# A routed kernel on one core: the second routing round counted between the token turns, the last filler found on all partitions, the filled expert's steps interleaved

## The chip, the cores and the metric

The kernel runs on one core of one Trainium2 chip. The metric is device time in microseconds (us) of one execution; three runs of the kernel before gave 656.56, 657.23 and 657.38 us, median 657.23. The core has a matrix engine (PE, its weight loads shown as PEld), a vector engine (DVE), a scalar engine (ACT), GpSimd (POOL) and a queue engine that mostly starts DMAs (SP). Each works through its own instructions in the order written; they wait for one another by semaphores.

## The reference

Three stages follow one another:

- Windowed attention with sinks: 2 batches, 8 heads, 768 positions, head size 64. Each query sees the 4 first keys and the 128 keys up to its own. The output is 1536 tokens of 512 columns.
- A routed expert layer. `logits = x @ w_gate` has 8 columns. All 1536 x 8 pairs are gone through in falling order of their logit; a token goes to the first expert that it meets with room left, and an expert takes at most `cap` = 192 tokens. So each expert is filled with exactly 192 tokens. `out[mask] = relu(x[mask] @ w1[e]) @ w2[e]`, with 1024 hidden columns.
- A dense layer over all tokens: `h = x @ w_in` (2048 columns), `g = max(h, 0) + alpha * min(h, 0)`, `g @ w_out`.

## The kernel before, in words

**Attention** fills the first 113 us. It leaves the token rows in DRAM (`x_rows`) and the gate logits in SBUF as 128 partitions x 12 tiles x 8 experts.

**Routing in rounds.** The greedy assignment is done in eight rounds (0 to 7), each of which fills one expert. A round r goes so:

1. `wanted_key(r)` and `wanted(r)` on DVE: each free token's best logit among the experts not yet full (`key`), and which expert that is (`want`).
2. The 1536 keys are laid out along a row on every partition (`rank_row`). In rounds 0 and 1 PE does it (`rows`, line 1304: the key column broadcast as the weights, the identity as the moving operand, 12 products of two passes each) and ACT copies three banks of 512 (`copy_row`). From round 2 on the keys are turned (`turn_keys`), stored to DRAM and loaded back on all partitions (`store_keys`, `load_row` on ACT's queue).
3. `compare(r, c)` on DVE for each of 12 columns c: which tokens rank before those of column c (`beats`, `ties`; three buffers, so column c waits until column c - 3 is counted). `count(r, c)` on PE (lines 1323 and 1325, 13 small matmuls) adds this up in PSUM: how many tokens before each one want each expert.
4. `fillers(r)` on DVE finds, per partition, the rank of the token that fills an expert first (`part_max`). `across(r)` on PE (line 1331) turns this column into a row on one partition, `first_filler(r)` on DVE (line 924) takes its minimum `top` on that partition, and `spread(r)` on PE (line 1336) multiplies it onto all partitions in PSUM.
5. `assign(r)` on DVE (from line 929): all tokens up to that rank go where they want. `before_and_loads(r)` on PE counts each expert's load and each token's place in it.
6. `close_expert(r)` and `slots(r)` on DVE (lines 951 to 974): which expert is now full, its number for the loads of its weights (`expert_known`), and each of its tokens' slot. Nearly every step is followed by a wait for itself (`chain.after`).
7. `picks(r)` on DVE (line 979): 12 comparisons, one per tile, in halves of six. `pick_tokens(r)` on PE (line 1355) waits for both halves and runs 24 one-column matmuls: one set of rows after the other, 12 tiles each. `token_numbers(r)` on DVE (line 992) copies the result to `tok_next` in two pieces and reports once.
8. `gather(r)` on POOL (line 551): two indirect DMAs fetch the expert's 192 rows from `x_rows` to `x_g`. SP loads the expert's `w1` in halves of 1 MB as soon as its number is known, and its `w2` (2 MB) when the gathers are in.

**Experts.** `turn_tokens(r)` on PE (line 1377) turns the gathered rows in two pieces, ACT copies each to `x_gt`. Then 12 products: `product(r, 0..7)` (line 1399, 8 passes of 192 columns each) with relu on ACT, and `product(r, 8..11)` (line 1408, 16 passes each), copied as `y_hi` by ACT and its rest `y_lo` by DVE (`y_rest`).

**Dense layer.** After two experts, 384 tokens go through `ffn(j)`: 16 steps of `up` (line 1495, 12 passes of 384 columns) and `down` (line 1506, 9 passes of 512).

**What sets the order.** PE's order is written out by hand. Round 0 stands alone before the experts; PE fills its waits there with `keep_clock(n)` (line 1170, matmuls of zeros of 512 columns). Round 1 runs beside expert 0, round 2 beside expert 1, rounds 3, 5 and 7 beside an ffn or the next expert, and so on: `routing_beside_expert(r, done)` is called after each product (and at half of products 8 to 11) and puts `count`, `across`, `spread`, `before_and_loads`, `pick_tokens` at fixed points; `routing_after_up` and `routing_beside_ffn` do so in the dense layer. DVE's order (`experts(j)`, `routing_beside_ffn`) is written out to match.

Round 1 before: two columns are counted after each of products 0 to 3 and one after each of 4 to 7, `across` stands in the middle of product 8, `spread` after it, `before_and_loads` in the middle of product 9, `pick_tokens` in the middle of product 11.

## Time and profile before

| | |
|---|---|
| median of three runs | 657.23 us |
| the profiled execution | 656.8 us |
| its span (first to last instruction) | 655.1 us |
| mean granted TensorE clock | 0.994 of full |
| PE busy | 630.3 us (96%) |
| DVE busy | 420.1 us (64%) |
| ACT busy | 299.6 us (46%) |
| first product of expert 0 starts | 150.73 us |

Times inside the trace are counted from the start of the span. Busy time is not the same as need: an engine with 64% may still set the end of one stretch. The fillers of `keep_clock` count as busy PE time. PEclk is the clock granted to the matrix engine as a share of full speed, which is 2.4 GHz; 0.50 is its lower level, 1.2 GHz.

### The profile page before, as it was taken

How to read it: one execution, taken by the hardware profiler on the slowest of the kernel's cores; microseconds unless marked ns; L12 is line 12 of the kernel's file. 1: busy time of each engine (PE TensorE's matmuls, PEld its weight loads, DVE VectorE, ACT ScalarE, POOL GpSimd, SP SyncE). 2: the span in 40 equal slices, each digit the busy share in tenths (PEclk: the TensorE clock that was granted, in tenths of full speed). 3: DMA queues.
4: the chain of work that ended last, by engine and by line, in shares of the span. 5: the costliest groups of instructions: out<-in, count | busy, mean ns of one | idle time of the engine just before them, and what ended most of it. 6: DMA issues, size and time to landing. Idle time of an engine off the chain costs nothing.

```text
span 655.1 us, 12913 instructions
## 1 busy us (share of the span) xinstructions
PE 630.3 (96%) x4964; PEld 557.6 (85%) x4964; DVE 420.1 (64%) x1147; ACT 299.6 (46%) x704; POOL 197.7 (30%) x210
## 2 busy tenths in 40 slices
PE   7799999889999999999999999999999999999995
PEld 4688898558979998889998888899999889999994
DVE  8688887977567778945559798447587420035551
ACT  5778783111122665532326555312365642346652
POOL 5888870010001342221113421211124410123222
PEclk9999999989999999999999999999999999999998
DMA  8377755443260234016203410370035700000001
GB/s 256 142 258 262 262 186 181 158 154 131 103 228 2 89 114 129 2 50 219 111 1 130 138 64 2 105 274 2 1 130 182 247 29 25 1 0 2 1 1 49
DMA packets 31286, 72.37 MB, mean 110 GB/s; under 512 B 2941, under 2 KB 3001, under 8 KB 31225
## 3 DMA queue, kind: packets, MB, share of 16 engines
q1 hardware_dynamic: 27232, 60.69, 26.8%
q0 software_dynamic: 2048, 6.29, 3.3%
q10 hardware_dynamic: 1944, 4.56, 2.1%
q8 instruction: 40, 0.66, 0.4%
q14 instruction: 22, 0.17, 0.1%
HBM read 65.22 MB, written 6.32 MB: 109 GB/s over the span
## 4 chain that ended last, share of the span: by engine, by line
PE 81%; DVE 5%; ACT 1%; POOL 1%; DMA 1%; issue 0%; POOLq 0%; ACTq 0%; DVEq 0%
PE bank L1495 21%; PE bank L1506 20%; PE bank L1408 13%; PE bank L1399 13%; PE bank L1323 3%; DVE beats L882 3%; PE bank L1242 2%; PE bank L1206 1%; PE bank L1188 1%; PE bank L1377 1%; PE bank L1355 1%; PE bank L1263 1%; PE bank L1304 1%; PE bank L1170 1%; DVE ties L891 1%; DMA x_g<-x_rows,tok_next 1%
## 5 line engine op out<-in xcount | busy, mean ns | idle before, releaser
L559 POOL TENSOR_TENSOR wi_lo<-w_in,wi_hi 128x512 fp32r<-128x512 f32 x64 | 85.9, 1346 | 278.6 <-ACT wi_hi L685 278.6
L882 DVE TENSOR_SCALAR beats<-rank_row,key 128x512 bf16<-128x512 f32 (+11 forms) x173 | 107.1, 642 | 18.4 <-PE bank L1325 18.4
L1506 PE MATMUL bank<-wo_hi,g_lo 128*128 128x512 f32 x192 | 76.0, 396 | 0.0
L1506 PE MATMUL bank<-wo_lo,g_hi 128*128 128x512 f32 x192 | 75.7, 394 | 0.0
L1506 PE MATMUL bank<-wo_hi,g_hi 128*128 128x512 f32 x192 | 75.4, 393 | 0.0
L1152 DVE SCALAR_TENSOR_TENSOR g<-bank,g_neg 128x384 f32<-128x384 f32 x64 | 35.5, 554 | 57.9 <-ACT g_neg L738 57.6
L736 ACT ACTIVATE g_neg<-bank 128x384 f32<-128x384 f32 x64 | 31.4, 491 | 78.9 <-PE bank L1495 78.9
L1495 PE MATMUL bank<-y_hi,wi_hi 128*128 128x384 f32 x256 | 58.5, 350 | 0.3 <-DVE g L1152 0.3
L619 ACT ACTIVATE prob<-neg_s,neg_max 128x260 f32<-128x260 f32 x96 | 48.9, 511 | 18.8 <-DVE neg_max L795 17.4
L711 ACT ACTIVATE h_t<-bank 128x192 f32<-128x192 f32 x64 | 21.1, 330 | 77.6 <-PE bank L1399 75.7
L1495 PE MATMUL bank<-y_hi,wi_lo 128*128 128x384 f32 x256 | 55.3, 337 | 0.0
L1495 PE MATMUL bank<-y_lo,wi_hi 128*128 128x384 f32 x256 | 54.7, 334 | 0.0
L1142 DVE TENSOR_TENSOR g_lo<-g,g_hi 128x384 fp32r<-128x384 f32 x64 | 44.7, 699 | 14.7 <-ACT g_hi L743 14.5
L1008 DVE TENSOR_TENSOR y_lo<-bank,y_hi 128x192 fp32r<-128x192 f32 x32 | 11.2, 351 | 58.6 <-ACT y_hi L722 58.5
L1495 PEld LDWEIGHTS bank<-y_hi,wi_hi 128*128 128x128 f32 x256 | 43.9, 188 | 5.0 <-issue 0.7
L1408 PE MATMUL bank<-h_t,w_b 128*128 128x192 f32 x256 | 47.7, 334 | 0.0
L1323 PEld LDWEIGHTS bank<-want,beats 128*128 128x128 bf16 x1008 | 34.1, 96 | 14.9 <-DVE beats L882 6.3
L551 POOL DMA_INDIRECT x_g<-x_rows,tok_next x16 | 18.4, 1152 | 93.6 <-DVE tok_next L992 91.2
L1495 PEld LDWEIGHTS bank<-y_hi,wi_lo 128*128 128x128 f32 x256 | 46.3, 188 | 0.0
L722 ACT CAST y_hi<-bank 128x192 fp32r<-128x192 f32 x32 | 10.2, 318 | 78.6 <-PE bank L1408 78.6
L1399 PE MATMUL bank<-x_gt,w_a 128*128 128x192 f32 x256 | 45.5, 331 | 0.6 <-ACT x_gt L701 0.6
L1399 PE MATMUL bank<-x_gt,w_b 128*128 128x192 f32 x256 | 45.3, 330 | 0.7 <-ACT x_gt L701 0.7
(163 smaller groups left out, 1377.2 us busy)
## 6 DMA issues: line engine op xcount, KB each, us to landing
w_a<-moe_w SPq DMA_DIRECT2D x8, 1024.0 KB, 7.3
w_a<-moe_w SPq DMA_DIRECT2D x4, 2048.0 KB, 8.9
w_b<-moe_w SPq DMA_DIRECT2D x8, 1024.0 KB, 5.1
w_b<-moe_w SPq DMA_DIRECT2D x4, 2048.0 KB, 8.8
k_raw<-k_t SPq DMA_DIRECT2D x11, 512.0 KB, 4.9
q_raw<-q_t SPq DMA_DIRECT2D x11, 512.0 KB, 4.0
w_in<-moe_w_in SPq DMA_DIRECT2D x8, 512.0 KB, 5.1
w_out<-moe_w_out SPq DMA_DIRECT2D x8, 512.0 KB, 5.5
```

Source lines behind the costliest of these rows:

```text
L559: nc.gpsimd.tensor_tensor(out=wi_lo[:, f % 2, :, :], in0=w_in[:, :, f * P:(f + 1) * P], in1=wi_hi[:, f % 2, :, :].bitcast(F32), op=ALU.sub ...
L619: nc.scalar.activation(prob[b][:, h, :], neg_s[:, h % 4, :], ACT.Exp, bias=neg_max[b][:, h:h + 1], scale=-1.0, accum_out=p_sum[b][:, h, 0: ...
L711: nc.scalar.activation(h_t[e][:, f, :], M_BANK[f % 2][:, 0:CAP], ACT.Relu).then_inc(h_copied, 1)
L736: nc.scalar.activation(g_neg[:, :], UP_BANK[f % 2][:, 0:GS], ACT.Relu, scale=-1.0).then_inc(neg_turned, 1)
L882: return nc.vector.tensor_scalar(out=beats[:, c % 3, lo:hi], in0=rank_row[:, lo:hi], scalar1=key[:, c:c + 1], scalar2=None, op0=op)
L1142: nc.vector.tensor_tensor(out=g_lo[:, f % 3, :], in0=g[:, f % 2, :], in1=g_hi[:, f % 3, :].bitcast(F32), op=ALU.subtract).then_inc(g_split, 1)
L1152: nc.vector.scalar_tensor_tensor(out=g[:, f % 2, :], in0=u, scalar=0.0, in1=g_neg[:, :], op0=ALU.max, op1=ALU.add).then_inc(g_ready, 1)
L1323: nc.tensor.matmul(COUNTS[:, t, :], beats[:, c % 3, t * P:(t + 1) * P], want[:, c, :], start=False, stop=False, skip_group_check=True)
L1399: last = nc.tensor.matmul(into, w1[e][:, c, k * P:(k + 1) * P], x_gt[e][:, c, :], start=(c == 0), stop=(c == DC - 1))
L1408: last = nc.tensor.matmul(into, w2[e][:, f, m * P:(m + 1) * P], h_t[e][:, f, :], start=(f == 0), stop=(f == EC - 1))
L1495: last = nc.tensor.matmul(UP_BANK[f % 2][:, 0:GS], w[:, f % 2, c, :], y[:, c, :], start=(n == 0), stop=(n == len(passes) - 1))
L1506: last = nc.tensor.matmul(DOWN_BANK[t][:, :], a[:, f % 3, t * P:(t + 1) * P], w[:, f % 2, :], start=(f == 0 and n == 0), stop=(f == FC - 1 ...
```

## The change

- `top` is now one value on each of 128 partitions. `across(r)` uses `part_max` broadcast to 128 columns as its weights, so that the row comes out on all partitions; `first_filler` takes the minimum on each, and `assign` reads `top` from SBUF. `spread(r)` and its two semaphores are gone, in all seven rounds that had it.
- `close_expert` and `slots` become one `fill_expert`: the same ten operations in another order, with four waits for a step's own end instead of seven. The wait for `room_ready` between them is gone.
- `picks` come in parts of 8 and 4 tiles. `pick_tokens` starts on the first part and goes tile by tile through both sets of rows. `token_numbers` reports each piece by itself, and `gather` waits for each piece by itself. In round 0 `token_numbers` now stands ahead of `wanted_key(1)`.
- Columns 0, 1 and 2 of round 1 are counted between and behind the two turns of expert 0's tokens (`turn_piece`). The other nine follow products 0 to 6, `across(1)` stands behind product 7, `before_and_loads(1)` in the middle of product 8, `pick_tokens(1)` behind product 9, `turn_keys(2)` behind product 10.
- Fillers: 4 instead of 8 before `across(0)`, 2 instead of 1 + 3 before `before_and_loads(0)`, 10 instead of 13 before `pick_tokens(0)`, none instead of 12 before the turns of expert 0's tokens, 4 instead of 14 before those of expert 1's.
- ACT's `store_keys(2)` stands before the last `y_hi` copy of expert 0 instead of behind it.

The diff, cut to its core (what is left out repeats the same renames in later stages):

```diff
         fills = sb("fills", [P, NT])
-        top = sb("top", [1, 1])
+        top = sb("top", [P, 1])
...
+        ACROSS = bank[7][:, 2 * P:3 * P]
         PICKED = bank[7][:, 3 * P + 2:3 * P + 6]
...
         TURNS = 2
+        PARTS = (range(0, 8), range(8, NT))
         NS_OUT = 2 * TURNS
...
             def gather(r):
-                pool.wait_ge(tok_ready, r + 1)
                 if r >= 2:
                     pool.wait_ge(x_turned, TURNS * (r - 1))
                 for k, (t, rows) in enumerate(ROWS[r % 2]):
                     n = TURNS * (r % 2) + k
+                    pool.wait_ge(tok_ready, TURNS * r + k + 1)
                     nc.gpsimd.indirect_dma_start(
                         out=x_g[rows, t, :], out_offset=None, in_=x_dram[:, :],
                         in_offset=bass.IndirectOffsetOnAxis(ap=tok_next[0:rows.stop - rows.start, n:n + 1], axis=0),
...
                         copy_x(r + 1)
+                    if r == 0 and m == 2:
+                        store_keys(2)
                 if r == 0:
-                    store_keys(2)
                     load_row(2)
...
             def first_filler(r):
                 dve.wait_ge(across_done, r + 1)
-                nc.vector.tensor_reduce(out=top[:, :], in_=ACROSS, axis=AX, op=ALU.min).then_inc(top_ready, 1)
+                chain.after(nc.vector.tensor_reduce(out=top[:, :], in_=ACROSS, axis=AX, op=ALU.min))
             def assign(r):
-                dve.wait_ge(top_spread, r + 1)
                 chain.after(nc.vector.scalar_tensor_tensor(
-                    out=got[:, :, :], in0=BEHIND.unsqueeze(2).to_broadcast([P, NT, E + 1]), scalar=TOP, in1=want[:, :, :],
+                    out=got[:, :, :], in0=BEHIND.unsqueeze(2).to_broadcast([P, NT, E + 1]), scalar=top[:, 0:1], in1=want[:, :, :],
                     op0=ALU.is_le, op1=ALU.mult))
                 nc.vector.tensor_tensor(out=assigned[:, :, :], in0=assigned[:, :, :], in1=got[:, :, 0:E], op=ALU.add)\
                   .then_inc(round_done, 1)
...
-            def close_expert(r):
+            def fill_expert(r):
                 e = r % 2
                 dve.wait_ge(loads_counted, r + 1)
                 chain.after(nc.vector.scalar_tensor_tensor(out=full_new[:, e, :], in0=LOADS, scalar=float(CAP),
                                                            in1=full[:, :], op0=ALU.is_ge, op1=ALU.subtract))
-                chain.after(nc.vector.tensor_tensor(out=numbered[:, :], in0=full_new[:, e, :], in1=expert_no[:, 0, :],
-                                                    op=ALU.mult))
-                chain.after(nc.vector.tensor_reduce(out=off[:, 0:1], in_=numbered[:, :], axis=AX, op=ALU.add))
+                nc.vector.tensor_tensor(out=numbered[:, :], in0=full_new[:, e, :], in1=expert_no[:, 0, :], op=ALU.mult)
+                nc.vector.tensor_tensor(out=full[:, :], in0=full[:, :], in1=full_new[:, e, :], op=ALU.add)
+                chain.after(nc.vector.tensor_tensor(out=lack[:, :, :], in0=assigned[:, :, :],
+                                                    in1=full_new[:, e, :].unsqueeze(1).to_broadcast([P, NT, E]), op=ALU.mult))
+                nc.vector.tensor_reduce(out=off[:, 0:1], in_=numbered[:, :], axis=AX, op=ALU.add)
+                nc.vector.tensor_scalar(out=full_pen[:, :], in0=LOADS, scalar1=float(CAP), scalar2=-BIG,
+                                        op0=ALU.is_ge, op1=ALU.mult)
+                chain.after(nc.vector.scalar_tensor_tensor(out=lack[:, :, :], in0=SLOTS, scalar=1.0, in1=lack[:, :, :],
+                                                           op0=ALU.add, op1=ALU.mult))
                 if r >= 2:
                     dve.wait_ge(w2_loaded[e], 16 * (r // 2))
                 nc.vector.tensor_scalar(out=expert_of[e][:, :], in0=off[:, 0:1], scalar1=-1.0, scalar2=float(E),
                                         op0=ALU.mult, op1=ALU.add).then_inc(expert_known, 1)
-                nc.vector.tensor_tensor(out=full[:, :], in0=full[:, :], in1=full_new[:, e, :], op=ALU.add)
-                chain.after(nc.vector.tensor_scalar(out=full_pen[:, :], in0=LOADS, scalar1=float(CAP), scalar2=-BIG,
-                                                    op0=ALU.is_ge, op1=ALU.mult))
                 nc.vector.tensor_scalar(out=start_row[:, :, 0:E], in0=LOADS[0:1, :].unsqueeze(1).to_broadcast([1, NT, E]),
                                         scalar1=1.0 - CAP, scalar2=None, op0=ALU.add).then_inc(room_ready, 1)
-            def slots(r):
-                e = r % 2
-                chain.after(nc.vector.tensor_tensor(out=lack[:, :, :], in0=assigned[:, :, :],
-                                                    in1=full_new[:, e, :].unsqueeze(1).to_broadcast([P, NT, E]), op=ALU.mult))
-                chain.after(nc.vector.scalar_tensor_tensor(out=lack[:, :, :], in0=SLOTS, scalar=1.0, in1=lack[:, :, :],
-                                                           op0=ALU.add, op1=ALU.mult))
                 chain.after(nc.vector.tensor_reduce(out=slot[:, :], in_=lack[:, :, :], axis=AX, op=ALU.add))
...
                     if r >= 2:
                         dve.wait_ge(gathered[r % 2][k], 16 * (r // 2))
-                    last = nc.vector.tensor_copy(tok_next[0:count, n:n + 1], PICKED[0:count, n:n + 1])
-                last.then_inc(tok_ready, 1)
+                    nc.vector.tensor_copy(tok_next[0:count, n:n + 1], PICKED[0:count, n:n + 1]).then_inc(tok_ready, 1)
...
             fillers(0)
             first_filler(0)
             assign(0)
-            close(0)
-            slots(0)
-            for tiles in HALVES:
+            fill_expert(0)
+            for tiles in PARTS:
                 picks(0, tiles)
+            token_numbers(0)
             wanted_key(1)
-            token_numbers(0)
             wanted(1)
             compare_all(1)
-            def filled(r):
-                slots(r)
-                for tiles in HALVES:
-                    picks(r, tiles)
...
+                    fill_expert(1)
+                    picks(1, PARTS[0])
                     y_rest(0, 0)
-                    close(1)
-                    slots(1)
+                    picks(1, PARTS[1])
+                    token_numbers(1)
+                    wanted_key(2)
                     y_rest(0, 1)
-                    for tiles in HALVES:
-                        picks(1, tiles)
-                    y_rest(0, 2)
-                    wanted_key(2)
-                    token_numbers(1)
-                    y_rest(0, 3)
                     wanted(2)
                     move_tokens(0)
+                    y_rest(0, 2)
+                    y_rest(0, 3)
                     for c in range(3):
                         compare(2, c)
...
-                    close(r + 1)
+                    fill_expert(r + 1)
                     wanted_key(r + 2)
-                    filled(r + 1)
+                    for tiles in PARTS:
+                        picks(r + 1, tiles)
                     token_numbers(r + 1)
                     wanted(r + 2)
                     y_rest(r, 0)
...
                 if f == 2:
-                    close(ra)
+                    fill_expert(ra)
                     if j < 2:
                         wanted_key(rb)
                 if f == 3:
-                    slots(ra)
                     if j < 2:
                         wanted(rb)
                     else:
                         assign_rest()
                 if f in (4, 5):
-                    picks(ra, HALVES[f - 4])
+                    picks(ra, PARTS[f - 4])
                 if f == 6:
                     token_numbers(ra)
                 if f in COLUMNS and j < 2:
...
             def across(r):
                 pe.wait_ge(part_ready, r + 1)
-                nc.tensor.matmul(ACROSS, part_max[:, :], ident[:, :], start=True, stop=True).then_inc(across_done, 1)
-            def spread(r):
-                pe.wait_ge(top_ready, r + 1)
-                nc.tensor.matmul(TOP, ones_row[:, :], top[:, :], start=True, stop=True).then_inc(top_spread, 1)
+                nc.tensor.matmul(ACROSS, part_max[:, 0:1].to_broadcast([P, P]), ident[:, :], start=True, stop=True)\
+                  .then_inc(across_done, 1)
...
             def pick_tokens(r):
-                pe.wait_ge(picks_ready, 2 * (r + 1))
-                for k, (t, rows) in enumerate(ROWS[r % 2]):
-                    n, count = TURNS * (r % 2) + k, rows.stop - rows.start
-                    at = t * P + rows.start - r % 2 * CAP
-                    for c in range(NT):
-                        last = nc.tensor.matmul(PICKED[0:count, n:n + 1], in_slot[:, c, at:at + count],
-                                                token_no[:, c:c + 1], start=(c == 0), stop=(c == NT - 1))
+                sets = sorted(enumerate(ROWS[r % 2]), key=lambda s: s[1][1].start - s[1][1].stop)
+                for part, tiles in enumerate(PARTS):
+                    pe.wait_ge(picks_ready, len(PARTS) * r + part + 1)
+                    for c in tiles:
+                        for k, (t, rows) in sets:
+                            n, count = TURNS * (r % 2) + k, rows.stop - rows.start
+                            at = t * P + rows.start - r % 2 * CAP
+                            last = nc.tensor.matmul(PICKED[0:count, n:n + 1], in_slot[:, c, at:at + count], token_no[:, c:c + 1],
+                                                    start=(c == 0 and count == P), stop=(c == NT - 1), skip_group_check=True)
                 last.then_inc(picked, 1)
             spare = PT_BANK[0]
             pe.wait_ge(consts_ready, CONSTS)
...
+            def turn_piece(r, k):
+                j, e = r // 2, r % 2
+                t, rows = ROWS[e][k]
+                pe.wait_ge(gathered[e][k], 16 * (j + 1))
+                if r == 0:
+                    pe.wait_ge(row_copied, 3 + k + 1)
+                elif e:
+                    wait_above(pe, o_copied, GT * j)
+                else:
+                    pe.wait_ge(y_copied, DC * r - 1 + k)
+                    if k == 0 and j < NG - 1:
+                        pe.wait_ge(keys_copied, KEYS_BESIDE_FFN[j - 1] - 1)
+                width = rows.stop - rows.start
+                for c in range(DC):
+                    last = nc.tensor.transpose(x_bank(r, k)[:, c * width:(c + 1) * width], x_g[rows, t, c * P:(c + 1) * P],
+                                               ident[rows, rows])
+                last.then_inc(x_turned, 1)
...
+            SECOND_ROUND = {1: (3,), 2: (4,), 3: (5, 6), 4: (7,), 5: (8,), 6: (9, 10), 7: (11,)}
             def routing_beside_expert(r, done):
                 if r == 0:
-                    if done <= 4:
-                        count(1, 2 * done - 2)
-                        count(1, 2 * done - 1)
-                    if 5 <= done <= 8:
-                        count(1, done + 3)
+                    if done in SECOND_ROUND:
+                        for c in SECOND_ROUND[done]:
+                            count(1, c)
+                    if done == 8:
+                        across(1)
                     if done == 8.5:
-                        across(1)
-                    if done == 9:
-                        spread(1)
-                    if done == 9.5:
                         before_and_loads(1)
-                    if done == 11.5:
+                    if done == 10:
                         pick_tokens(1)
-                    if done == 12:
+                    if done == 11:
...
                     if done == 12:
                         across(r + 1)
                 if r in (2, 4):
-                    if done == 1:
-                        spread(r + 1)
                     if done == 3:
...
-                keep_clock(3 if c < NT - 1 else 8, spare)
+                keep_clock(3 if c < NT - 1 else 4, spare)
             across(0)
-            keep_clock(1, spare)
-            spread(0)
-            keep_clock(3, spare)
+            keep_clock(2, spare)
             before_and_loads(0)
-            keep_clock(13, spare)
+            keep_clock(10, spare)
             pick_tokens(0)
             for c in range(3):
                 rows(1, c)
-            keep_clock(12, spare)
-            turn_tokens(0)
+            turn_piece(0, 0)
+            count(1, 0)
+            count(1, 1)
+            turn_piece(0, 1)
+            count(1, 2)
             for j in range(NG):
                 for k in range(NM):
...
                         turn_tokens(2 * j + 1)
                 if j == 0:
-                    keep_clock(14, DOWN_BANK[2])
+                    keep_clock(4, DOWN_BANK[2])
                     turn_tokens(1)
```

## Rows read from the trace of the kernel before

**Rows 1.** The page, part 1: busy us, share of span, instructions.

```profile
PE 630.3 (96%) x4964; PEld 557.6 (85%) x4964; DVE 420.1 (64%) x1147; ACT 299.6 (46%) x704; POOL 197.7 (30%) x210
```

**Rows 2.** The page, part 4: chain that ended last, shares by engine.

```profile
PE 81%; DVE 5%; ACT 1%; POOL 1%; DMA 1%; issue 0%; POOLq 0%; ACTq 0%; DVEq 0%
```

**Rows 3.** The chain of waits, 108 to 190 us: start us, us, what.

```profile
138.95 2.25 DVE in_slot L979 x12
...
142.18 4.50 PE bank L1304 x24
146.68 2.59 PE bank L1170 x12
...
150.73 1.57 PE bank L1399 x8
...
156.60 1.13 DVE beats L882 x2
...
163.51 0.28 PE bank L1323 x12
...
168.65 0.31 PE bank L1331 x2
...
170.46 0.31 PE bank L1336 x2
...
172.66 5.27 PE bank L1408 x32
177.93 0.87 PE bank L1355 x24
```

**Rows 4.** Timeline of DVE: start us, us, instruction, idle time before it and releaser.

```profile
133.52 0.17 DVE L920 TENSOR_REDUCE part_max<-fills 128x1 f32<-128x12 f32 x1
134.79 0.28 DVE L924 TENSOR_REDUCE top<-bank 1x1 f32<-1x128 f32 x1 [1.11 <-PE bank L1331]
135.54 0.33 DVE L929 SCALAR_TENSOR_TENSOR got<-bank,want 128x108 bf16<-128x108 f32 x1 [0.47 <-PE bank L1336]
...
136.87 0.17 DVE L951 SCALAR_TENSOR_TENSOR full_new<-bank,full 128x8 f32<-128x8 f32 x1 [0.45 <-PE bank L1345]
...
141.68 0.17 DVE L865 TENSOR_TENSOR key<-best,cap_val 128x12 f32<-128x12 f32 x1
142.21 0.22 DVE L992 CAST tok_next<-bank 128x1 uint32<-128x1 f32 x2 [0.36 <-PE bank L1355]
...
144.44 0.35 DVE L891 SCALAR_TENSOR_TENSOR ties<-rank_row,key,tri_after 128x128 bf16<-128x128 f32 x1 [0.60 <-ACT rank_row L660]
...
153.15 0.42 DVE L882 TENSOR_SCALAR beats<-rank_row,key 128x384 bf16<-128x384 f32 x1 [4.01 <-PE bank L1325]
```

**Rows 5.** Timeline of POOL, same columns.

```profile
143.34 1.16 POOL L551 DMA_INDIRECT x_g<-x_rows,tok_next  x1 [39.37 <-DVE tok_next L992]
```

**Rows 6.** DMA issued between 143.3 and 144 us: us to landing.

```profile
x_g<-x_rows,tok_next POOLq DMA_INDIRECT x1, 5.1
```

**Rows 7.** The tile x_g, over all its gathers.

```profile
DMA to landing us min/median/max: 3.0/3.9/5.5
```

**Rows 8.** Timeline of SP, same columns as DVE's.

```profile
138.69 1.35 SPq L419 DMA_DIRECT2D w_a<-moe_w  x2
```

**Rows 9.** Half-microsecond windows: busy us by engine, PEclk, DMA share, GB/s.

```profile
142.50:143.00 0.50, 0.50 (x5) 0.50 (x5) 0.43 (x3) 0.00 (x0) 0.00 (x0) 0.57 1.04 406
...
145.50:146.00 0.50, 0.50 (x4) 0.50 (x4) 0.50 (x3) 0.48 (x1) 0.50 (x1) 0.52 1.14 430
...
146.50:147.00 0.50, 0.50 (x5) 0.25 (x4) 0.50 (x2) 0.29 (x1) 0.00 (x0) 1.00 0.42 98
```

**Rows 10.** The line L1304: duration ns min/median/max, first and last start.

```profile
L1304 PEld LDWEIGHTS bank<-ident,key x48: 185/190/333, 113.8 to 146.3; 128*128 128x128 f32 x48
```

**Rows 11.** Timeline of PE, same columns.

```profile
180.14 3.18 PE L1170 MATMUL bank<-zeros 128*128 128x512 bf16 x14
...
184.09 0.66 PE L1377 MATMUL bank<-ident,x_g 128*128 128x128 f32 x4 [0.38 <-DMA x_g<-x_rows,tok_next]
```

More of the change, by code:

```diff
@@ L1124, in routing_beside_ffn @@
                     if f == 7:
[L1125 removed]
+                        fill_expert(7)
                     if f == 8:
[L1127 removed]
+                        for tiles in PARTS:
+                            picks(7, tiles)
                     if f == 10:
```

34 lines of the change are left out of this document (4 added, 30 removed).

## The prediction

> **What bounds the kernel now.** I read the busy times first: the matrix engine is busy 96% of the span [rows 1]. Then the chain of waits by engine: 81% of it is PE, 5% DVE [rows 2]. So nearly all later stretches are PE running one product behind another, and a change there is worth what it takes out of PE's own queue. The exception is the stretch in order of time from 133 to 185 us, which I read next as a chain [rows 3]: round 0 stands alone, DVE's small steps set its pace, and PE fills the waits with zeros; then come the fillers ahead of the turns, expert 0 with round 1 beside it, and again fillers until the gather of expert 1 lands. Last I read single engines there: DVE [rows 4], POOL [rows 5], SP [rows 8], PE [rows 11], the landings [rows 6, 7] and the granted clock [rows 9].
>
> **Round 0 up to the token numbers.** `part_max` is done at 133.52 + 0.17 = 133.69, but DVE starts `top` only at 134.79, since PE is still in its 8 fillers. A filler costs 2.59/12 = 0.22 us [rows 3]; with 4 of them PE is free at about 133.5, so `across` starts at once, near 133.75. From its start to `top` it took some 0.4 us before. Its weights now have 128 columns instead of 1; line 1304 loads such weights in 190 ns at full clock [rows 10], so I add 0.1 (bounds 0 to 0.2, twice one pass's excess at most). `top` starts at 134.3, and `got`, which waited 0.47 us for `spread` [rows 4], follows at 134.6 instead of 135.54: 0.9 gained. `assign` and the load count are the same, so `full_new` comes at 135.9.
>
> From `full_new` (136.87) to the first pick (138.95) ten steps take 2.08 us. Of seven waits for a step's own end four remain, and the one for `room_ready` goes too. Steps that don't wait start about 0.08 apart, those that wait about 0.2 (8 columns) to 0.29 (96 columns): 0.20 for `full_new`, 0.15 for two steps, 0.29 for `lack`, 0.16 for two, 0.29 for `lack`, 0.24 for two and 0.28 for `slot` are 1.6; 0.5 gained (bounds 0.2 and 0.6). The first pick is at 137.5. The 12 picks take 2.25, so they end at 139.8. PE's 24 matmuls took 0.87 behind the last pick [rows 3]; now 16 of them run beside the last four picks, and 8 x 0.04 = 0.3 remain. `tok_next` starts at 140.25 instead of 142.21. Gain 1.95.
>
> `wanted_key(1)` now stands behind it: `key` is ready at about 140.45 + 0.75 = 141.2, where it was 141.68 + 0.17 = 141.85. PE's 24 passes for the row started at 142.18, held by its picks, and now start at 141.25. DVE's comparisons started at 144.44, 2.3 behind that; now at about 143.4. The first three columns took until 153.15 - 4.01 = 149.14 [rows 4], so they are ready by 148.1, and column 0 some 0.7 earlier, by 147.4.
>
> **The gather.** POOL began it 0.9 after `tok_next` (142.43 to 143.34) and it landed 5.1 later [rows 5, 6], at 148.4, where the quickest of all gathers took 3.0 [rows 7]. What lay in its way is `w1` of expert 0: SP issued it at 138.69 [rows 8], and the DMA engines are full until 146.5 and fall to a share of 0.42 behind it [rows 9]. In the change the gather starts 2.0 earlier, at 141.35, but the expert's number now stands behind both `lack` steps and two more, some 0.5 later behind `full_new`, so `w1` moves only 0.9 - 0.5 = 0.4 earlier. If the gather always comes behind `w1`, it lands at 148.4 - 0.4 = 148.0; if it takes 5.1 from its start, at 146.4. I take 147.2, between them.
>
> By the Trainium skill (DMA: Bandwidth & Descriptors, Queues, rings and completion order), each DMA engine goes round-robin between the queues it has work for, a packet at a time. By that the landing would go with its issue, 146.4, and the sum below would be 0.5 better, no more, as the comparisons hold next. That the landing took 5.1 here against 3.0 at best [rows 6, 7] shows that the company costs, and not which order is served.
>
> **The turns of expert 0.** Turn of piece 0: 147.2 to 147.7. Counts of columns 0 and 1: 0.8 with the start row, and 0.3. Piece 1: 0.45. Its copy by ACT, with column 2 counted beside it, 0.4. The first product starts at 149.6 instead of 150.73 [rows 3]: 1.1 gained, bounds 0.4 (landing at 148.2) and 1.8 (landing at 146.4, the comparisons just in time). The 12 fillers (2.59) that go would have had to wait for the gather in any case, which is why they bring only this.
>
> **Expert 0 with round 1 beside it.** From 150.73 to the turns of expert 1, 183.25 (behind 14 fillers of 3.18 from 180.14 [rows 11]), are 32.5 us. What goes: three of 12 counts at 0.28 to 0.30 and the start row's 0.4, 1.3; PE's waits for the comparisons, 168.65 - 150.73 = 17.9 less the products before it (1.57 + 8 x 1.41 = 12.85) less 12 counts (3.6) less that 0.4, 1.0; `spread`, 0.31 [rows 3]; ten fillers, 2.2. Together 4.8. The waits do not return: a column costs DVE 0.26 + 1.13 = 1.39, PE takes 1.70 per product and count and 2.0 with two counts; DVE starts column 3 at 148.2, when column 0 is counted, and PE wants it at 151.1. DVE's last column is done near 160, PE wants it at 162. `across` stands one product of 1.41 behind the last count, `fillers` needs 1.0; `assign` needs 0.95 of the half product of 1.41. The filling of expert 1 (1.6), 12 picks (2.25) and a `y_rest` (0.3) take 4.2, and PE brings a half and a whole product, 4.3: level, up to 0.2 lost.
> The cover for the gather of expert 1: it landed at 184.09 [rows 11], 5.3 behind the end of `pick_tokens` (178.80). Behind it now stand two products (4 x 1.32 = 5.3 by the 5.27 of four halves), `turn_keys` and four fillers (0.9), 6.3 in all. So it is just covered. `w1` of expert 1 moves closer to it (its number comes 0.5 later behind `full_new`, `tok_next` 0.9 earlier), and if it is served last, 0.7 of the cover is lacking. I take 0.3 gained besides, since the 0.38 that PE waited between the pieces [rows 11] goes; bounds -0.7 and 0.4.
>
> **The later rounds.** Five more `spread`s go (rounds 2 to 6), at PE's own 0.31: 1.55. The wider weights of `across` cost 0 to 0.1 in six places; I take 1.5 (bounds 1.0 and 1.6). What DVE saves there is not on the path. `fill_expert` in one piece lies behind `up(2)`; `down(2)`, which waits for DVE's next split, is two ups and two downs away, so I cost this at nothing; it would cost what DVE is late, under 1 us. The moved `store_keys(2)` holds ACT's last `y_hi` copy only if `turn_keys` is late; it is a product ahead.
>
> **The clock.** Before, PE idled and ran one-column matmuls from 139.5 to 142.1, and the clock fell from 1.00 to 0.50 within 142.5 to 143.0 and came back at 146.0 [rows 9]; that is 1.2 instead of 2.4 GHz for 3.4 us, during the key rows, where it cost little. The change takes fillers away on both sides of them. From 137.8 on PE has the picks, the rows, and then until 149.6 only turns and counts with waits. I expect the clock to be low in part of this and into the first products. Weights took 333 ns at the low clock against 190 [rows 10], a factor of 1.75; 3.4 us at it do the work of 1.9, so at most 1.5 is lost. I take 1.0.
>
> **Sum.** 1.1 + 4.8 + 0.3 + 1.5 - 1.0 = 6.7. The profiled execution took 656.8 (span 655.1 and 1.7 around it), which becomes 650.1. It was 0.4 under the median, so the median becomes 657.23 - 6.7 = 650.5.
>
> **Rivals.**
> - Clock kept high: the products start at full speed as in the trace before, when fillers stood there. Gain 7.7, 649.5. For it: the low spell could end with the rows. Against it: no filler stands between rows and products any more, and in the trace the clock fell behind a stretch without fillers. 20%.
> - Hidden anyway: both gathers land with `w1` and the clock is lost in full. 0.4 + 4.8 - 0.7 + 1.5 - 1.5 = 4.5, 652.7. For it: 5.1 against 3.0. 20%.
> - Slower: the clock falls before expert 0 and the mix of products and counts doesn't bring it back until the fillers of expert 1. The trace shows the mix holding a high clock, and a return only under the rows of line 1304. Expert 0 is 27.8 us of work then; at a factor of 1.75 it costs 20.9 more, less 7.7: 670.4. It decides from 7.7/0.75 = 10.3 us of work, 18 us at the low clock. 6%.
> - The removal doesn't pay: PE waits in the later stretches for something else, as long as it did for `spread`, and expert 1's cover is short by a further 3 to 4 us, so that the time stays within 0.2%: 657. Against it: 5.3 is the measured lag. 4%.
> - The forecast: 50%.
>
> A measurement of this kernel tells about 0.2%, 1.3 us, from no change. Faster by more: 50 + 20 + 20 = 90%, within: 4%, slower: 6%. The range 648.6 to 653.2: the lower end is all bounds at their best (1.8 + 4.8 + 0.4 + 1.6 = 8.6), the upper the second rival and 0.5 for DVE level with PE in the picks.
>
> **What would show it.** `got` within 0.9 us of `part_max`; the first pick 1.6 behind `full_new`; `tok_next` near 140.3; the first product near 149.6, 27.8 from it to the turns of expert 1, with no wait of a count for `beats`; PEclk at 0.50 in windows after 146. I am wrong if the first product starts after 150.3, if expert 0's products run at 0.5 for more than 4 us, if PE waits over 1 us for the gather of expert 1, or if from there to the end less than 1 us is gained.

## The result, and the profile after

The changed kernel took 671.14 us (median of 4 runs, 670.96 to 675.26) against 657.18 for the one before (4 runs): ratio 1.0229, 95% interval 1.0189 to 1.0269. It is slower by 14 us where I forecast 6.7 faster. Its profiled execution has a span of 669.5 us, 14.4 more, and a mean granted clock of 0.976 instead of 0.994.

The page answers to [rows 1, 2]: PE is as large a share as before, but its busy time is up 13.5 us (643.8 against 630.3) with 51 instructions fewer. So the loss is in PE's own work and not in its waits.

```profile
PE 643.8 (96%) x4913; PEld 576.7 (86%) x4919; DVE 420.1 (63%) x1147; ACT 300.1 (45%) x704; POOL 195.9 (29%) x210
...
PE 82%; DVE 5%; ACT 1%; POOL 0%; issue 0%; POOLq 0%; ACTq 0%; DVEq 0%
```

DVE's timeline, start and duration in us, answers to [rows 4]:

```profile
134.31 0.29 DVE L925 TENSOR_REDUCE top<-bank 128x1 f32<-128x128 f32 x1 [0.58 <-PE bank L1312]
134.64 0.33 DVE L929 SCALAR_TENSOR_TENSOR got<-bank,top,want 128x108 bf16<-128x108 f32 x1
...
135.96 0.17 DVE L953 SCALAR_TENSOR_TENSOR full_new<-bank,full 128x8 f32<-128x8 f32 x1 [0.45 <-PE bank L1322]
...
137.54 2.24 DVE L975 TENSOR_SCALAR in_slot<-slot_iota,slot 128x192 f16<-128x192 f16 x12
141.98 0.21 DVE L988 CAST tok_next<-bank 128x1 uint32<-128x1 f32 x2 [2.21 <-PE bank L1335]
...
142.69 0.17 DVE L866 TENSOR_TENSOR key<-best,cap_val 128x12 f32<-128x12 f32 x1
...
145.65 0.35 DVE L892 SCALAR_TENSOR_TENSOR ties<-rank_row,key,tri_after 128x128 bf16<-128x128 f32 x1 [1.35 <-ACT rank_row L660]
```

Up to the first pick the forecast holds to 0.1 us: `top` 134.31 (134.3), `got` 134.64 (134.6), `full_new` 135.96 (135.9), first pick 137.54 (137.5). Then `tok_next` comes at 141.98 instead of 140.25, and everything behind it with it: `key`, the comparisons (145.65 instead of 143.4), and the gather, which POOL starts at 143.06. From the end of the last pick to `tok_next` 0.45 us were forecast; it took 2.2 (139.78 to 141.98).

POOL's timeline:

```profile
143.06 1.17 POOL L551 DMA_INDIRECT x_g<-x_rows,tok_next  x1 [39.03 <-DVE tok_next L988]
```

The chain of waits (start us, us, what) shows why, and that it goes on through the kernel. Its rows for line 1335 are `pick_tokens`, which was line 1355 with 0.87 us in [rows 3]:

```profile
139.12 2.84 PE bank L1335 x24
...
147.71 1.86 DVE beats L883 x5
...
151.34 1.57 PE bank L1384 x8
...
167.48 3.97 PE bank L1393 x24
171.45 2.66 PE bank L1335 x24
...
235.16 2.67 PE bank L1335 x24
237.83 3.83 PE bank L1475 x12
...
365.90 2.76 PE bank L1335 x24
368.66 4.14 PE bank L1475 x12
372.80 3.00 PE bank L1486 x9
```

The same 24 matmuls take 2.7 to 2.8 us, eight times in all. The first product of expert 0 now waits for round 1's comparisons (`beats`, until 149.56) and not for the gather. And behind the picks in the ffns the 12 passes of `up` take 3.83 and 4.14 us, where they took 2.3 at the same place before; in rounds 4 and 7 `down` is slow too. Round 2 in the chain of the kernel before:

```profile
238.75 0.77 PE bank L1355 x24
239.51 2.30 PE bank L1495 x12
```

The windows of the changed kernel there (busy us of PE, PEld, DVE, ACT, POOL, then PEclk, DMA share, GB/s) show the clock at its lower level, 1.2 GHz:

```profile
238.00:239.00 1.00, 1.00 (x5) 1.00 (x5) 1.00 (x4) 0.00 (x0) 0.23 (x1) 0.57 0.00 0
239.00:240.00 1.00, 1.00 (x5) 1.00 (x4) 0.15 (x1) 0.00 (x0) 1.00 (x1) 0.50 0.08 16
240.00:241.00 1.00, 1.00 (x5) 1.00 (x4) 0.00 (x0) 0.00 (x0) 0.70 (x1) 0.50 0.28 41
```

Before, the clock was never low in the ffns until the last 4 us of the kernel. It now fell behind the picks of rounds 2, 4, 6 and 7, and these four falls cost some 1.5, 2.8, 1.6 and 2.8 us, 8.7 in all, read as the excess of the `up` and `down` behind each pick.

Cut into stretches, each from the profiled executions, the kernels compare so (us). "To routing" ends where DVE starts `lm`; "round 0" ends with the first product of expert 0, "expert 0" with the first of expert 1, "expert 1" with the first `up`:

| kernel | to routing | round 0 | expert 0 | expert 1 | the rest | span | median |
|---|---|---|---|---|---|---|---|
| before | 112.95 | 37.78 | 34.69 | 26.77 | 442.9 | 655.1 | 657.2 |
| after | 113.01 | 38.33 | 30.79 | 26.51 | 460.9 | 669.5 | 671.1 |
| e1 sets apart | 112.48 | 37.70 | 32.78 | 28.20 | 441.8 | 653.0 | 654.3 |
| e2 same width | 113.81 | 37.55 | 32.41 | 29.01 | 439.3 | 652.1 | 653.2 |
| e5 fillers back | 112.36 | 37.44 | 30.23 | 27.30 | 439.3 | 646.6 | 651.3 |
| e6 gather ahead | 112.79 | 36.20 | 30.06 | 26.51 | 439.1 | 644.7 | 646.6 |
| e7 both | 115.61 | 35.86 | 28.69 | 26.51 | 439.3 | 646.0 | 645.8 |
| e8 old counts | 116.30 | 36.64 | 35.64 | 26.50 | 439.2 | 654.3 | 651.4 |
| e10 old counts, gather ahead | 113.56 | 35.29 | 33.51 | 26.55 | 439.2 | 648.1 | 650.4 |
| e11 before, gather ahead | 115.10 | 36.30 | 34.61 | 27.31 | 442.9 | 656.2 | 656.7 |

So the change did shorten expert 0 by 3.9 us, and lost 0.55 in round 0 and 18.0 in the rest. No kernel touches the attention stage, yet "to routing" varies by 4 us; the medians carry that too. Each row is one execution. The one of e8 was its slowest of six (656.2 us, the others 651.1 to 653.6), and the one of e5 its fastest.

### The profile page after: what moved, and what is told of

It is laid out like the page before. It is cut to its first block, busy times and chain, and to the rows that moved or that the text cites. A ratio compares the mean times of both kernels' runs of the same rounds, so it can differ in the third digit from the quotient of the medians.

```text
span 669.5 us, 12819 instructions
## 1 busy us (share of the span) xinstructions
PE 643.8 (96%) x4913; PEld 576.7 (86%) x4919; DVE 420.1 (63%) x1147; ACT 300.1 (45%) x704; POOL 195.9 (29%) x210
## 4 chain that ended last, share of the span: by engine, by line
PE 82%; DVE 5%; ACT 1%; POOL 0%; issue 0%; POOLq 0%; ACTq 0%; DVEq 0%
PE bank L1475 20%; PE bank L1486 20%; PE bank L1393 13%; PE bank L1384 13%; PE bank L1304 3%; PE bank L1335 3%; DVE beats L883 2%; PE bank L1223 2%; PE bank L1187 1%; PE bank L1169 1%; PE bank L1357 1%; PE bank L1244 1%; DVE ties L892 1%; PE bank L1285 0%; PE bank L1319 0%; POOL out L580 0%
## 5 line engine op out<-in xcount | busy, mean ns | idle before, releaser
L1475 PE MATMUL bank<-y_hi,wi_hi 128*128 128x384 f32 x256 | 60.6, 360 | 1.3 <-DVE g L1133 1.3
L1475 PE MATMUL bank<-y_hi,wi_lo 128*128 128x384 f32 x256 | 57.7, 348 | 0.0
L1475 PE MATMUL bank<-y_lo,wi_hi 128*128 128x384 f32 x256 | 56.9, 345 | 0.0
L1475 PEld LDWEIGHTS bank<-y_hi,wi_hi 128*128 128x128 f32 x256 | 45.7, 195 | 5.8 <-DVE g L1133 2.5
L1001 DVE TENSOR_TENSOR y_lo<-bank,y_hi 128x192 fp32r<-128x192 f32 x32 | 11.3, 354 | 60.9 <-ACT y_hi L722 60.3
L1475 PEld LDWEIGHTS bank<-y_hi,wi_lo 128*128 128x128 f32 x256 | 48.5, 197 | 0.0
L1475 PEld LDWEIGHTS bank<-y_lo,wi_hi 128*128 128x128 f32 x256 | 47.5, 196 | 0.0
L722 ACT CAST y_hi<-bank 128x192 fp32r<-128x192 f32 x32 | 10.2, 319 | 83.0 <-PE bank L1393 83.0
L1304 PEld LDWEIGHTS bank<-want,beats 128*128 128x128 bf16 x1008 | 34.1, 96 | 15.2 <-DVE beats L883 6.6
L551 POOL DMA_INDIRECT x_g<-x_rows,tok_next x16 | 16.3, 1020 | 101.5 <-DVE tok_next L988 99.0
```

Source lines behind the costliest of these rows:

```text
L1304: nc.tensor.matmul(COUNTS[:, t, :], beats[:, c % 3, t * P:(t + 1) * P], want[:, c, :], start=False, stop=False, skip_group_check=True)
L1475: last = nc.tensor.matmul(UP_BANK[f % 2][:, 0:GS], w[:, f % 2, c, :], y[:, c, :], start=(n == 0), stop=(n == len(passes) - 1))
```

## The experiments

**e1_sets_apart.** The changed kernel with the two loops of `pick_tokens` swapped inside each part:

```diff
-                    for c in tiles:
-                        for k, (t, rows) in sets:
+                    for k, (t, rows) in sets:
+                        for c in tiles:
```

> The changed kernel with one edit: inside each part, pick_tokens goes through one set of rows and then the other (8 tiles of the 128-wide set, 8 of the 64-wide, then 4 and 4), not tile by tile. Theory W (each switch of PE between 128-column and 64-column weights costs about (2.75 - 0.90)/22 = 0.084 us): 3 switches instead of 23, so the 24 matmuls of a round take 0.83 + 3 x 0.084 = 1.0 to 1.1 us instead of 2.7 to 2.8. The clock no longer falls behind them in the ffns, which cost 1.5 + 2.8 + 1.6 + 2.9 = 8.7 us. Total 671.1 - 8 x 1.7 - 8.7 = 648.8 us. Theory D (each change of the PSUM column costs): the same. Rival R (the loss lies elsewhere, in the order of counts and turns or the missing fillers): the picks get shorter but the time stays over 660 us.

Measured: 654.26 us, ratio to before 0.9947 (0.9931 to 0.9964). Timeline of PE in round 2, and the chain around experts 0 and 1:

```profile
237.52 1.09 PE L1335 MATMUL bank<-token_no,in_slot 128*128 128x1 f16 x24
```

```profile
138.61 0.70 PE bank L1335 x16
...
140.90 6.36 DMA x_g<-x_rows,tok_next
...
150.18 2.93 PE bank L1384 x8
...
153.43 2.64 PE bank L1384 x8
...
156.37 1.40 PE bank L1384 x8
...
175.49 6.09 DMA x_g<-x_rows,tok_next
```

The picks take 1.1 us, and two swapped lines give back 17 us. Rival R falls: with this order the kernel is faster than before. But 5.5 us more were expected. The chain shows where they are: the first products of expert 0 take 2.93 and 2.64 us where the third takes 1.40, the clock being at 0.50 from 149.0 to 155.8, and both gathers take over 6 us to land.

**e2_same_width.** Tile by tile as in the change, but 128 columns of weights for both sets (`token_numbers` reads the 64 rows from where they then come out; that line is left out here):

```diff
-  at = t * P + rows.start - r % 2 * CAP
-  ... nc.tensor.matmul(PICKED[0:count, n:n + 1], in_slot[:, c, at:at + count], ...
+  at = min(t * P + rows.start - r % 2 * CAP, CAP - P)
+  ... nc.tensor.matmul(PICKED[:, n:n + 1], in_slot[:, c, at:at + P], ...
```

> The changed kernel, still tile by tile through both sets, but the 64-row set is picked with a full 128-column slice of in_slot as weights (its own 64 columns and 64 of its neighbours'), and its 64 rows are read from where they come out. So the PSUM column changes with every matmul as before, the weight width never. Theory W: the 24 matmuls take 0.9 us, total 671.1 - 8 x 1.9 - 8.7 = 647.3 us. Theory D: they stay at 2.8 us, total 671 us.

Measured: 653.16 us, ratio 0.9931 (0.9916 to 0.9947). Round 2's picks on PE, then the chain:

```profile
239.14 0.75 PE L1336 MATMUL bank<-token_no,in_slot 128*128 128x1 f16 x24
```

```profile
142.10 6.57 DMA x_g<-x_rows,tok_next
...
151.36 2.93 PE bank L1385 x8
...
175.29 6.67 DMA x_g<-x_rows,tok_next
...
183.77 7.97 PE bank L1385 x32
```

0.75 us: the changing PSUM column costs nothing, theory D falls. Where the changed kernel took 2.2 us from the last pick of round 0 to `tok_next`, this one takes 0.44, as forecast. PE's part of it, from the chain:

```profile
140.64 0.37 PE bank L1336 x8
```

No window of an ffn shows a low clock up to the last 6 us of the kernel, so the four falls there belonged to the slow picks. As in e1, 6 us are missing against the forecast of this run, at the same places (2.93, 7.97 instead of 5.47, landings of 6.6 us).

The weight loads show what the width does. PEld in the changed kernel, and in this one:

```profile
235.10 0.80 PEld L1335 LDWEIGHTS bank<-token_no,in_slot 128*64 128x64 f16 x7
```

```profile
239.14 0.34 PEld L1336 LDWEIGHTS bank<-token_no,in_slot 128*128 128x128 f16 x11 [0.28 <-issue]
```

In the changed kernel 7 loads fill 0.80 us, one per 0.114, about the time of one load (106 ns median); the loads stand one behind another. With one width, 11 loads fill 0.34 us, one per 0.031, though each takes 96 ns: a load runs while others are under way. The Trainium skill (TensorE: Matmul & The Clock Gate, Step-by-step: what each phase is for) says that PE pulls weight loads ahead of running matmuls. Both traces agree: a load starts before the matmul ahead of it has ended (by the trace, which models those ends). What the changed kernel has lost is the overlap of one load with the next. That the hardware can't overlap loads of different width is my reading; what is shown is that changes between 128 and 64 columns cost the overlap. No run alternates two other widths, so it stays open whether any change costs this or only one between the full 128 columns and fewer.

**e3_before_tilewise.** The kernel before with `pick_tokens` tile by tile, nothing else.

> The kernel before with one edit: pick_tokens goes tile by tile through both sets (it still waits for all 12 picks). Theory W or D: 24 matmuls take 2.8 instead of 0.9 us in each of 8 rounds, +15 us, and the clock falls behind them in the ffns, +8.7 at most: 672 to 681 us. Rival R: within 2 us of 657.

Measured: 682.28 us, ratio 1.035 (1.0317 to 1.0384), just over the 672 to 681 that were expected. This one edit costs 25 us; the picks take 2.94 us also here:

```profile
142.73 2.94 PE L1355 MATMUL bank<-token_no,in_slot 128*128 128x1 f16 x24 [1.70 <-DVE in_slot L979]
```

From the first `up` on this kernel is 19.0 us longer than the one before: some 11.3 by the slower picks of rounds 2 to 7 and 7.6 by four falls of the clock. They stand behind the picks of rounds 2, 5, 6 and 7 here, not of 2, 4, 6 and 7 (and one more behind round 1's), so the clock doesn't fall behind the slow picks at the same places in every kernel.

**e4_runs.** The run length of one width differs by round: 12, 4, 2, 1, 4, 2, 12, 1 tiles.

> The changed kernel, with runs of 12, 4, 2, 1, 4, 2, 12 and 1 tiles of one set before the other's in rounds 0 to 7 (within the parts of 8 and 4 tiles): 3, 5, 11, 23, 5, 11, 3 and 23 switches of width. Theory W or D, cost in proportion to switches at 0.084 us: 1.0, 1.2, 1.7, 2.7, 1.2, 1.7, 1.0 and 2.7 us for the 24 matmuls. If instead any interleaving costs a fixed amount, all but those with 3 switches take 2.7. Clock: falls behind round 7 (23 switches, in the ffn) and not behind rounds 4 and 6. Total about 671.1 - 8 x 1.85 + (3 x 2 + 5 x 2 + 11 x 2 + 23 x 2) x 0.084 - 8.7 + 2.9 = 657.6 us.

Measured: one run, 662.6 us, 5.0 more than expected, as e1 and e2 were 5.5 and 5.9 over theirs. PE's timeline, rounds 0 to 7 in order:

```profile
139.92 1.19 PE L1337 MATMUL bank<-token_no,in_slot 128*128 128x1 f16 x24 [1.12 <-DVE in_slot L975]
...
174.76 1.26 PE L1337 MATMUL bank<-token_no,in_slot 128*128 128x1 f16 x24
...
237.41 1.79 PE L1337 MATMUL bank<-token_no,in_slot 128*128 128x1 f16 x24
...
298.58 2.85 PE L1337 MATMUL bank<-token_no,in_slot 128*128 128x1 f16 x24
...
367.14 1.27 PE L1337 MATMUL bank<-token_no,in_slot 128*128 128x1 f16 x24
...
427.79 1.78 PE L1337 MATMUL bank<-token_no,in_slot 128*128 128x1 f16 x24
...
494.12 1.10 PE L1337 MATMUL bank<-token_no,in_slot 128*128 128x1 f16 x24
...
512.01 2.83 PE L1337 MATMUL bank<-token_no,in_slot 128*128 128x1 f16 x24
```

3, 5, 11 and 23 switches give 1.10, 1.26, 1.78 and 2.84 us: 0.087 us per switch over the whole range, in proportion to their number (round 0's 1.19 holds a wait for the picks). The clock fell behind the 2.84 of rounds 3 and 7, and behind no other round's in the ffns or experts 2 to 5; it was also low in expert 0's first products (147.5 to 157.7), as in e1 and e2, which is where the 5 us are likely to lie.

**e9_all_64.** Tile by tile, the 128-row set in two halves of 64, so that the width stays and the place of the weights changes.

> The changed kernel, tile by tile, with the 128-row set picked as two halves of 64 rows: 36 matmuls a round, all with 64-column weights, whose place in the array still changes (first half, second half, and the one of the 64-row set). Theory W (the change of width costs): 36 x 0.03 = 1.1 to 1.5 us a round, no fall of the clock in the ffns, about 655 us. Theory P (any change of the weights' place costs 0.08): 24 changes a round, 3.1 us or more, 672 us or more.

Measured: one run, 655.05 us, as expected of the width.

```profile
238.64 0.92 PE L1336 MATMUL bank<-token_no,in_slot 128*64 128x1 f16 x36
```

36 matmuls in 0.92 us, though the place of the weights changes 24 times. It is the width and not the place.

**e5_fillers_back**, on e2: `keep_clock(15)` before and `keep_clock(4)` behind `pick_tokens(0)`, `keep_clock(14)` before the first turn, 11 instead of 4 before expert 1's.

> The kernel of e2_same_width (653.2 us) with fillers in every wait of PE around the first turns: 15 instead of 10 before pick_tokens(0), 4 behind it, 14 before the first turn of expert 0's tokens, 11 instead of 4 before those of expert 1's. Theory C (what keeps e1 and e2 from 648 is the clock, which falls where the fillers are gone and is low in the first products): in e2 the first product of expert 0 took 2.93 instead of 1.57 us and the first four of expert 1 7.97 instead of 5.47, the turns 0.4 more, 4.4 in all. With the clock held: 653.2 - 4.4 = 648.8 us, PEclk 1.00 from 140 to 190 us. Theory G (what is missing is the late landing of the gathers): the clock doesn't matter, 653 us.

Measured: 651.25 us (648.52 to 652.38), ratio 0.9913 (0.9895 to 0.9931). The clock is 1.00 from 125 us to the last stretch, and the chain is:

```profile
140.66 6.46 DMA x_g<-x_rows,tok_next
...
149.80 1.57 PE bank L1385 x8
...
178.71 6.54 DMA rank_row<-key_row
```

The first product takes 1.57 us again, and expert 0 and 1 together 3.9 us less than in e2, close to the 4.4 of theory C (the clock). The median is only 1.9 below e2's: the profiled execution is the fastest of six, and the mean clocks of the six run from 0.988 to 0.997 (e2: 0.980 to 0.987). The chain also shows a new wait: the key row for round 2 lands 6.54 us after its issue and holds the counts of expert 1 (27.30 instead of 26.51).

**e6_gather_ahead**, on e2, one wait on SP ahead of the second half of `w1`:

```diff
                 for half in range(2):
+                    if half and r < 2:
+                        for k in range(TURNS):
+                            sp.wait_ge(gathered[e][k], 16 * (r // 2 + 1))
```

> The kernel of e2_same_width with one wait more on SP: for experts 0 and 1 the second half of w1 is issued only when both gathers of that expert are in. Theory G (the gathers take 5.9 to 6.8 us from issue because w1 runs in the same DMA engines): they land 3.0 to 4.5 us after issue, the first product of expert 0 starts some 2 us earlier (the comparisons hold it then), and PE waits 2 us less before the turns of expert 1: 653.2 - 4 = 649.2 us. The second half of w1 is wanted 7 us after the first product, and 1 MB takes about 3 us, so no new wait. Theory C: the gathers may land sooner but what counts is the clock, 652 to 654 us. Rival: gathers don't wait for w1, landing unchanged, 653.

Measured: 646.64 us (646.45 to 648.61), ratio 0.9854 (0.9835 to 0.9874). Gathers of round 0, median from issue to landing, and the first product:

```profile
x_g<-x_rows,tok_next POOLq DMA_INDIRECT x2, 3.3
```

```profile
148.99 2.93 PE L1388 MATMUL bank<-x_gt,w_a 128*128 128x192 f32 x8
```

Landing falls from 5.9 (e2) to 3.3 us for expert 0, from 6.8 to 3.4 for expert 1. Theory G (the gathers) holds, and 6.5 us came where it said 4: expert 0's clock was still low (2.93 for the first product), but expert 1's no longer. In e2 PE stood 1.6 us for that gather before the turns, here not at all; that the wait was what lowered the clock there is likely, not shown.

Why `w1` costs the gather 3 us, the DMA packets of e2 show. Its gather was issued at 142.10 us (queue, packets, MB, share): first the packets of `w1`'s queue in 142 to 146 us, in which the gather's queue has none, then both queues in 146 to 149:

```profile
q1 hardware_dynamic: 787, 1.58, 104.2%
```

```profile
q0 software_dynamic: 128, 0.39, 37.6%
q1 hardware_dynamic: 55, 0.08, 7.4%
```

All 128 packets of the gather come behind 146.1 us, when 28 KB of `w1`'s 2 MB are left: 4.0 us after its issue, where it takes 1.9 in e6 and e11, which have nothing of `w1` in flight by then. It lands 1.7 to 2.0 us behind `w1`'s last packet in the kernel before, in the changed one, in e1 and in e2. The Trainium skill (DMA: Bandwidth & Descriptors, Queues, rings and completion order) has each DMA engine go round-robin between the queues that it has work for. These traces don't agree: the gather was served behind `w1`. Why stays open.

**e7_both**: e6 with fillers (15, 4, 4 before the first turn, 6 behind it, 4 before expert 1's).

> Both edits on the kernel of e2_same_width: the second half of w1 behind the gathers, and fillers (15 before pick_tokens(0), 4 behind it, 4 before the first turn, 6 behind it, 4 before expert 1's turns). If C and G both hold and add up: 653.2 - 4.4 - 3.5 = 645.3 us. If they are the same loss seen twice: 648 to 649 us.

Measured: 645.81 us (644.57 to 647.85), ratio 0.9822 (0.9806 to 0.9839): the fastest version, 11.4 us under the kernel before. The stretches show 1.7 us less than e6 in round 0 and expert 0; the median is only 0.8 lower, with overlapping runs. C and G add up in part: from round 0 to the end of expert 1, e5 is 4.0 us below e2, e6 6.2, and e7 7.9, not 10.2. With the gather of expert 1 in time, the clock of its first products isn't low to begin with, so e5 and e6 both count that piece.

**e8_old_counts**: e2 with round 1's counts, `across`, `pick_tokens` and the 13, 12 and 14 fillers placed as before the change. The fewer fillers ahead of `across(0)` and `before_and_loads(0)` stay.

> The kernel of e2_same_width with the second round laid out as before the change: columns 0 to 11 counted behind products 0 to 7, across, before_and_loads and pick_tokens at their old points, turn_keys and the store of the keys too, 13, 12 and 14 fillers as before. So only the top on all partitions, the fill_expert order and the picks in parts are left of the change. Expected gain over the kernel before: five spreads 1.55 and round 1's 0.3, picks 0.2 shorter in seven rounds 1.4, round 0 about 1 of its 2 us (the gather lands behind w1): 4.2, 653.0 us. If it comes out below e2_same_width, the new layout of counts and fillers costs time by itself.

Measured: 651.42 us (651.13 to 656.2), ratio 0.9918 (0.9901 to 0.9936). That is 1.7 below e2, with overlapping intervals, and level with e5: without the early gathers, the new layout of counts and turns brings nothing over the old one. In its profiled execution, the slowest, the clock was low from 153.5 to 160.3 us although 12 fillers stood ahead of the turns; that is in its 35.64 of expert 0.

**e10_old_counts_gather**: e8 with e6's wait.

> The kernel of e8_old_counts (651.4 us: the second round laid out as before the change, with all the old fillers) with the second half of w1 behind the gathers. Theory L (the new layout of counts and fillers pays only when the gathers land early): here 12 fillers stand before the first turn and 14 before those of expert 1, so the earlier landing brings 1.5 to 2.5 us at most: 649 to 650 us, over e7_both's 645.8. Rival (the gather is all of it): the same as e6 and e7, 646 us.

Measured: 650.44 us, ratio 0.9902 (0.9877 to 0.9926). Against e6 and e7 this says that the new layout is worth 3.8 to 4.6 us once the gathers land early; against e8, that early gathers are worth 1.0 at most with the old layout, within the noise.

**e11_before_gather**: the kernel before with e6's wait.

> The kernel before with the second half of w1 behind the gathers, nothing else. Before, fillers stood until 149.1 us where the gathers landed at 148.4 and 148.7, and PE waited 0.38 us for the second piece of expert 1: the gathers land 1.5 to 2 us sooner behind fillers that do not end sooner, so 656.8 to 657.2 us, no difference. If it is faster by more than 1 us, w1's traffic held more than the gathers.

Measured: 656.72 us, ratio 1.0001 (0.9983 to 1.002), no difference, as expected: the fillers stood there. Its trace is 1.5 us shorter in round 0 for another reason: the clock stayed high, and the key rows took 2.87 instead of 4.50 us. PE's program is the same there, so whether the clock falls differs between executions.

## Why the prediction was wrong

- **The step that failed** is "PE's 24 matmuls took 0.87 behind the last pick [rows 3]; now 16 of them run beside the last four picks, and 8 x 0.04 = 0.3 remain", and with it the silence on `pick_tokens` in rounds 1 to 7. I carried a price from an order with one change of width to an order with 23. The count of instructions was the same; the neighbours were not. With the width constant the step would have held: e2 took 0.37 us behind the last pick and 0.75 for all 24. As built it measures 2.8 us (also in e3 and e4): 1.9 more in each of 8 rounds, 15 us.
- **What followed from it** was not among my cases: four falls of the clock in the ffns, 8.7 us. Together 24 us lost, which leaves 647; e2 stands at 653, and e5 and e6 show the 6 us between as the low clock and the late gathers of the first two experts.
- **The slower rival** gave 670.4, close to the measured 671.1, for a mechanism that did not happen: expert 0 ran at full clock in the changed kernel. The nearness is chance.
- **Round 0 until the picks**: right to 0.1 us. So were the wider weights of `across` (0.52 from `across` to `top` against 0.4 + 0.1).
- **The gather of expert 0**: from POOL's start (143.06) to the first turn (the row below) it took 4.6 us, as it started later. The forecast took a landing at 147.2, between "always behind `w1`" and "5.1 from its start". The packets show it behind `w1` whenever `w1` was in flight (see e6_gather_ahead); the changed kernel's landed at 147.66. In e1, where it started early, the turn came at 147.31, but that execution reached routing 0.5 us sooner. Counted from there, the turn is 0.6 us later than forecast and the first product (150.18) about 1.

```profile
147.70 0.66 PE L1357 MATMUL bank<-ident,x_g 128*128 128x128 f32 x4 [0.40 <-DMA x_g<-x_rows,tok_next]
```

- **Round 0 as a whole**: 1.1 us forecast, with a lower bound of 0.4. With the picks mended, e1 and e2 gain 0.1 and 0.2: the gather is late, and behind it the turns and counts take 2.9 and 2.6 us instead of 2.4. e6, with the early gather, gains 1.6. So this term too was wrong, and the rival "hidden anyway" had its gather right.

- **Expert 0 with round 1**: the forecast was 27.8 from first product to the turns of expert 1. The changed kernel took 180.41 - 151.34 = 29.1, which is 27.2 without the slower picks, 0.6 better than forecast. No count waited for a comparison there.
- **The gather of expert 1**: I had it just covered. In the changed kernel it was (3.9 us gained in expert 0 with the picks' loss inside); in e1 and e2, where `tok_next` comes nearer to `w1`, it landed 6.1 and 6.7 us after issue, and PE stood 1.0 and 1.6 us behind its fillers. The bound of 0.7 was too small.
- **The later rounds**: forecast 1.5 gained. With one width (e2) the rest and expert 1's `spread` give 3.6 + 0.3; some of that is the shorter picks, 0.75 against 0.92 us in six rounds, and `across`, 0.22 against 0.31 in the chain.
- **The clock** term: 1.0 forecast. In the changed kernel nothing at that place; in e2 4.4 (expert 0's first products, and the turns and first products of expert 1). The reason I gave, that no filler stands there, is borne out by e5 and e7; e8 shows one execution in which the clock fell all the same. The factor of 1.75, taken from weight loads, is 1.87 for products.

## What to carry to other kernels

Before reordering small matmuls, look at the shape of their weights: runs of one width cost 0.03 to 0.04 us each, every change between 128 and 64 columns 0.09 on top, so group by width, or pad the narrower operand if the interleaving is wanted. A price read from a trace holds for the neighbours it was read with. And taking fillers out of a wait pays only if what ended the wait moves too: here the order of two DMAs decided whether the new layout was worth nothing or some 4 us.

## What was not expected of the hardware

- Loads of alternating width (128 and 64 columns, f16) run one per 0.114 to 0.118 us, those of one width one per 0.031.
- The clock fell in the ffns behind 2.8 us of `pick_tokens`, in which PE never waited (PEclk 1.00 and PE busy 1.00 from 235 to 237 us). It did so behind all four rounds there in the changed kernel (2, 4, 6, 7), in e3 behind three of these. Behind 0.75 to 1.8 us of them (e1, e2, e4) it did not in the same places.
- A gather issued by POOL while `w1` is in flight moves its first packet only when all but 28 to 44 KB of `w1`'s 2 MB are out (rounds 0 of the kernel before, the changed one, e1 and e2).
- Low clock makes a product of 8 passes 2.93 instead of 1.57 us, a factor of 1.87, not the 1.75 taken from weight loads.
- In ten of the thirteen profiled executions (not in the kernel before, e1 and e10) the clock is low for 3 to 7 us somewhere in the attention stage (12 to 31 us) or in round 0 (120 to 127), where PE's program is the same in all. Routing starts between 112.4 and 116.3 us; the low stretches account for part of that (e10, without one, starts at 113.6). The cause stays open.
